# PV with both halves of V in one stationary tile, denominators from summed chunks, output tiles turned in their accumulator's bank

### What is the reference?

```python
scores = scale * np.matmul(q, k.transpose(0, 1, 3, 2))     # q, k, v: (4, 12, 448, 64)
scores = cap * np.tanh(scores / cap)
attn = np.exp(scores - max); attn = attn / (sum(attn) + 1e-09)
o = np.matmul(attn, v)
x = o.transpose(0, 2, 1, 3).reshape(1792, 768)
h = x @ w_in                                               # w_in: (768, 2048)
g = np.where(h > 0.0, h, np.exp(np.minimum(h, 0.0)) - 1.0)
return g @ w_out                                           # w_out: (2048, 768)
```

### What was edited?

- The stationary tile of PV in batches 1 to 3 is now [V high | V low], 128 columns, and is multiplied with the high and with the low probabilities. The upper 64 partitions of the product are copied out by ScalarE (`copy_low`), and VectorE adds the two halves (`add_parts`).
- The denominators no longer come out of PV: VectorE adds the four chunks of probabilities of a head (`sum_chunks`), ScalarE rounds the sum, VectorE takes the low rest, and four matmuls for a pair of heads with a half tile of ones add over the partitions (`denominators`). VectorE inverts straight from the accumulator.
- Output tiles are transposed back into the bank of their own accumulator, and the bank that this frees holds the denominators.
- The ELU takes two ScalarE operations (Relu, Exp) and one VectorE operation less.
- The gaps are filled anew: four hidden tiles to a head in the first four heads of a batch, then output tiles in quarters (12 matmuls each), one quarter to a gap.

```diff
+def quarters(first, count):
+    items = []
+    for n in range(first, first + count):
+        items.append(("y", n // 4, n % 4))
+        if n % 4 == 0 and n:
+            items.append(("yt", n // 4 - 1))
+    return items
 GAPS = (
-    [[[("h", 0), ("yt", -1)], [("h", 1)], [("h", 2)]]]
-    + [[[("h", t)], [("h", t + 1)], [("h", t + 2)]] for t in (3, 6, 9, 12)]
-    + [[[], [("h", 15)], []]]
-    + [[[("y", c, 0)], [("yt", c - 1)] if c else [], [("y", c, 1)]] for c in range(CO - 1)]
-    + [[[], [("yt", CO - 2)], [("y", CO - 1, 0), ("flush",), ("y", CO - 1, 1)]]]
+    [[[("yt", -1), ("h", 0)], [("h", 1)], [("h", 2), ("h", 3)]]]
+    + [[[("h", t)], [("h", t + 1)], [("h", t + 2), ("h", t + 3)]] for t in (4, 8, 12)]
+    + [[quarters(3 * n + u, 1) for u in range(3)] for n in range(7)]
+    + [[[], [], quarters(21, 2) + [("flush",)] + quarters(23, 1)]]
 )
...
             def prob_v(m):
...
-                    vh, vl = v_hi[i][:, c, :], v_lo[i][:, c, :]
-                    nc.tensor.matmul(o_ps[i][:, 0:S], vh, prob_hi[u][:, j, :], start=c == 0, stop=False)
-                    nc.tensor.matmul(o_ps[i][:, 0:S], vh, prob_lo[u][:, j, :], start=False, stop=False)
-                    last = nc.tensor.matmul(o_ps[i][:, 0:S], vl, prob_hi[u][:, j, :], start=False, stop=c == NT - 1)
+                    both = v_pair[i][:, c, :, :].rearrange("p a d -> p (a d)")
+                    nc.tensor.matmul(o_ps[i][:, 0:S], both, prob_hi[u][:, j, :], start=c == 0, stop=False)
+                    last = nc.tensor.matmul(o_ps[i][:, 0:S], both, prob_lo[u][:, j, :], start=False, stop=c == NT - 1)
                 last.then_inc(pv_done, 1)
+
+            def denominators(p):
+                pe.wait_ge(recip_ready, 2 * p)
+                for i in range(2):
+                    pe.wait_ge(sum_lo_ready, 2 * (p - PAIRS) + i + 1)
+                    nc.tensor.matmul(den_ps[:, 0:S], ones_half[i][:, :], sum_hi[i][:, :], start=i == 0, stop=False)
+                    last = nc.tensor.matmul(den_ps[:, 0:S], ones_half[i][:, :], sum_lo[i][:, :],
+                                            start=False, stop=i == 1)
+                last.then_inc(den_done, 1)
...
+            def round_sum(n):
+                act.wait_ge(sums_ready, 3 * (n - H + 1))
+                wait(act, den_done, (n - H) // 2)
+                nc.scalar.copy(sum_hi[n % 2][:, :], sums[:, :]).then_inc(sum_hi_ready, 1)
...
-                nc.scalar.activation(e_sb[t % 2][:, :], acc_ps[t % 2][:, 0:S], ACT.Exp).then_inc(e_ready, 1)
+                nc.scalar.activation(e[:, :], acc_ps[t % 2][:, 0:S], ACT.Relu, scale=-1.0).then_inc(neg_ready, 1)
+                act.wait_ge(neg_ready, a + 1)
+                nc.scalar.activation(e[:, :], e[:, :], ACT.Exp, scale=-1.0).then_inc(e_ready, 1)
...
+            def sum_chunks(m):
+                n, u = m // 2, m % 2
+                dve.wait_ge(prob_ready, m + 1)
+                if u == 0:
+                    wait(dve, sum_lo_ready, n - H)
+                    nc.vector.tensor_add(sums[:, :], prob[0][:, 0, :], prob[0][:, 1, :]).then_inc(sums_ready, 1)
+                else:
+                    for j in range(2):
+                        dve.wait_ge(sums_ready, 3 * (n - H) + j + 1)
+                        nc.vector.tensor_add(sums[:, :], sums[:, :], prob[1][:, j, :]).then_inc(sums_ready, 1)
+
+            def low_sum(n):
+                dve.wait_ge(sum_hi_ready, n - H + 1)
+                nc.vector.tensor_sub(sum_lo[n % 2][:, :], sums[:, :],
+                                     sum_hi[n % 2][:, :].bitcast(F32)).then_inc(sum_lo_ready, 1)
+
+            def add_parts(n):
...
+                nc.vector.tensor_add(x_raw[mine, p % PAIRS, :], o_ps[i][0:D, 0:S], o_lo[i][:, :]).then_inc(x_added, 1)
...
-                nc.vector.tensor_scalar(e[:, :], e[:, :], 1.0, -1.0, ALU.min, ALU.add).then_inc(elu_neg_ready, 1)
-                dve.wait_ge(elu_neg_ready, a + 1)
-                nc.vector.scalar_tensor_tensor(out=e[:, :], in0=acc_ps[t % 2][:, 0:S], scalar=0.0, in1=e[:, :],
-                                               op0=ALU.max, op1=ALU.add).then_inc(g_sum_ready, 1)
+                nc.vector.scalar_tensor_tensor(out=e[:, :], in0=e[:, :], scalar=-1.0, in1=acc_ps[t % 2][:, 0:S],
+                                               op0=ALU.add, op1=ALU.max).then_inc(g_sum_ready, 1)
```

More of the change, by code:

```diff
@@ L53, in chunk_of @@
         return item[1]
-    return KF + 2 * item[1] + item[2] if item[0] == "y" else None
+    return KF + 2 * item[1] + item[2] // 2 if item[0] == "y" else None
 def ahead(m, item, lead):
     w = chunk_of(item)
-    if w is None:
+    if w is None or item[0] == "y" and item[2] % 2:
         return None
@@ L96, in attention_feed_forward @@
         q_los = [sb(f"q_los{i}", [P, S], F32R) for i in range(2)]
-        v_hi = [sb(f"v_hi{i}", [T, NT, P], F32R) for i in range(2)]
-        v_lo = [sb(f"v_lo{i}", [T, NT, P], F32R) for i in range(2)]
+        v_pair = [sb(f"v_pair{i}", [T, NT, 2, D], F32R) for i in range(2)]
+        ones_half = [sb(f"ones_half{i}", [T, P], F32R) for i in range(2)]
         prob = [sb(f"prob{u}", [T, 2, S]) for u in range(2)]
@@ L102, in attention_feed_forward @@
         prob_lo = [sb(f"prob_lo{u}", [T, 2, S], F32R) for u in range(2)]
+        sums = sb("sums", [T, S])
+        sum_hi = [sb(f"sum_hi{i}", [T, S], F32R) for i in range(2)]
+        sum_lo = [sb(f"sum_lo{i}", [T, S], F32R) for i in range(2)]
+        o_lo = [sb(f"o_lo{i}", [D, S]) for i in range(2)]
         denom = [sb(f"denom{i}", [P, S]) for i in range(2)]
@@ L146, in attention_feed_forward @@
         denom_copied = sem("denom_copied")
+        sums_ready = sem("sums_ready")
+        sum_hi_ready = sem("sum_hi_ready")
+        sum_lo_ready = sem("sum_lo_ready")
+        den_done = sem("den_done")
+        o_lo_copied = sem("o_lo_copied")
+        x_added = sem("x_added")
         recip_ready = sem("recip_ready")
@@ L183, in turned_of @@
         def turned_of(n):
-            return yt_ps if n < H and n % 2 else qk_ps
+            return den_ps if n < H and n % 2 else t_ps
         def v_cols(i):
@@ L218, in load_v @@
                 else:
-                    wait(sp, v_ready, n - 1)
+                    wait(sp, v_ready, n - 1 - H)
                 sp.dma_start(v_nat[i][:, :, v_cols(i)], v_t[b, s]).then_inc(v_loaded[i], 16)
@@ L251, in weights @@
                 c = chunk_of(item)
-                if c is None:
+                if c is None or item[0] == "y" and item[2] % 2:
                     return
@@ L291, in _ @@
             for tiles, cols in ((CO - 1, slice(0, DM - P)), (CO, slice(DM - P, DM))):
-                sp.wait_ge(y_rows_ready, (B - 1) * CO + tiles + 1)
+                sp.wait_ge(y_rows_ready, (B - 1) * CO + tiles)
                 sp.dma_start(out_t[B - 1][:, :, cols], y_rows[:, :, cols]).then_inc(last_stored, 16)
@@ L306, in transpose_qk @@
                     src = qk_nat[i][:, c].rearrange("p a d -> p (a d)")
-                    last = nc.tensor.transpose(t_ps[:, c * T:(c + 1) * T], src, ident[0:T, 0:T])
+                    last = nc.tensor.transpose(turned[:, c * T:(c + 1) * T], src, ident[0:T, 0:T])
                 last.then_inc(qk_transposed, 1)
@@ L339, in prob_v_whole, with o_free @@
                 last.then_inc(pv_done, 1)
+            def o_free(n):
+                if n < H:
+                    wait(pe, denom_copied, n + 1)
+                else:
+                    pe.wait_ge(x_added, n - H + 1)
             def prob_v(m):
@@ L392, in hidden @@
                 weights_here(m, t)
+                if t < 2:
+                    wait(pe, y_rows_ready, m * CO - 1 + t)
                 if t == 0:
@@ L401, in hidden, with output @@
                     hidden_part(t, range(KI)).then_inc(chunk_done, 1)
[L403 to L412, removed]
+            def output(m, c, quarter):
+                w = KF + 2 * c + quarter // 2
+                if quarter % 2 == 0:
+                    weights_here(m, w)
+                if c == 0 and quarter == 0:
+                    pe.wait_ge(g_ready, m * KF + KF - 1)
+                if c == 0 and quarter == 3:
+                    pe.wait_ge(g_ready, (m + 1) * KF)
+                if quarter == 0 and c >= 2:
+                    pe.wait_ge(y_rows_ready, m * CO + c - 1)
+                at = quarter // 2 * HALF
+                first = quarter % 2 * QUARTER
+                last = product(acc_ps[c % 2], w, range(first, first + QUARTER), lambda a: g_hi[:, at + a, :],
+                               lambda a: g_lo[:, at + a, :], quarter == 0, quarter == 3)
+                if quarter % 2:
+                    last.then_inc(chunk_done, 1)
             def turn(m, c):
                 pe.wait_ge(y_copied, m * CO + c + 1)
-                pe.wait_ge(y_rows_ready, m * CO + c + 1)
                 for t in range(NT):
-                    last = nc.tensor.transpose(yt_ps[0:T, t * P:(t + 1) * P],
+                    last = nc.tensor.transpose(acc_ps[c % 2][0:T, t * P:(t + 1) * P],
```

(111 more changed lines are left out.)

38 lines of the change are left out of this document (21 added, 17 removed).

### What does the profiler show before the change?

The page is one execution under the profiler, slowest core; times in us unless marked ns, Lnnn a source line. Parts: engine busy times, 40 slices in busy tenths (PEclk is TensorE's granted clock), DMA queues, the critical chain, the costliest instruction groups (busy, mean ns, idle before and its releaser), DMA issues.

```text
span 737.8 us, 9494 instructions
## 1 busy us (share of the span) xinstructions
PE 718.2 (97%) x3566; PEld 634.6 (86%) x3566; DVE 491.1 (67%) x740; ACT 418.4 (57%) x547; POOL 87.9 (12%) x70
## 2 busy tenths in 40 slices
PE   8999799998999999999999999999999999999996
PEld 7655589997999899999999899999999999999995
DVE  3788799998654877798756578687956475553000
ACT  5988567787676646667665655666855551110000
POOL 3333332432323000000000000000000000000000
PEclk9999999999999999999999999999999999999999
DMA  5255368678667676556464466566545435666542
GB/s 126 62 145 133 110 199 269 230 254 252 224 208 248 189 216 189 189 175 209 161 193 148 146 182 203 154 200 194 193 147 175 157 126 209 216 226 238 221 171 76
DMA packets 118238, 135.90 MB, mean 184 GB/s; under 512 B 69328, under 2 KB 94352, under 8 KB 112048
## 3 DMA queue, kind: packets, MB, share of 16 engines
q1 hardware_dynamic: 117232, 131.16, 55.3%
q0 software_dynamic: 960, 4.13, 2.0%
HBM read 104.60 MB, written 30.67 MB: 183 GB/s over the span
## 4 chain that ended last, share of the span: by engine, by line
PE 91%; DMA 3%; ACT 2%; DVE 1%; SPq 1%; issue 1%; POOL 0%; ACTq 0%
PE acc_ps L362 21%; PE acc_ps L363 21%; PE acc_ps L364 21%; PE s_ps L322 4%; PE s_ps L323 4%; PE o_ps L337 4%; PE o_ps L352 4%; PE o_ps L353 4%; PE o_ps L354 4%; DMA qk_nat<-in_k 3%; PE qk_ps L307 2%; PE yt_ps L419 1%; SPq L211 1%; PE o_ps L445 1%; PE acc_ps L322 1%
## 5 line engine op out<-in xcount | busy, mean ns | idle before, releaser
L362 PE MATMUL acc_ps<-x_hi,w_pair 128*128 128x448 f32 x384 | 141.9, 370 | 2.9 <-DVE g_lo L687 2.2
L362 PE MATMUL acc_ps<-g_hi,w_pair 128*128 128x448 f32 x384 | 141.5, 369 | 0.0
L363 PE MATMUL acc_ps<-x_lo,w_pair 128*128 128x448 f32 x384 | 141.1, 368 | 0.0
L364 PE MATMUL acc_ps<-x_hi,w_pair 128*128 128x448 f32 x384 | 141.0, 367 | 0.0
L363 PE MATMUL acc_ps<-g_lo,w_pair 128*128 128x448 f32 x384 | 141.0, 367 | 0.0
L364 PE MATMUL acc_ps<-g_hi,w_pair 128*128 128x448 f32 x384 | 140.8, 367 | 0.0
L623 DVE TENSOR_TENSOR prob_lo<-prob,prob_hi 112x896 fp32r<-112x896 f32 x72 | 81.6, 1134 | 60.7 <-ACT prob_hi L516 60.7
L543 ACT ACTIVATE e_sb<-acc_ps 128x448 f32<-128x448 f32 x64 | 34.9, 545 | 115.4 <-PE acc_ps L364 115.4
L516 ACT CAST prob_hi<-prob 112x896 fp32r<-112x896 f32 x72 | 67.9, 943 | 50.4 <-PE o_ps L354 49.1
L508 ACT ACTIVATE prob<-prob,cap_sb 112x896 f32<-112x896 f32 x84 | 87.8, 1045 | 2.7
L505 ACT ACTIVATE prob<-s_ps,tanh_scale 112x896 f32<-112x896 f32 x78 | 78.6, 1008 | 12.1 <-PE s_ps L323 11.3
(11 more groups left out here) (69 smaller groups left out, 994.2 us busy)
## 6 DMA issues: line engine op xcount, KB each, us to landing
w_pair<-w_split SPq DMA_DIRECT2D x48, 768.0 KB, 4.8
w_pair<-w_split SPq DMA_DIRECT2D x36, 1024.0 KB, 5.0
w_split<-w_pair SPq DMA_DIRECT2D x16, 768.0 KB, 5.3
w_split<-w_pair SPq DMA_DIRECT2D x12, 1024.0 KB, 6.6
w_raw<-in_moe_w_in SPq DMA_DIRECT2D x16, 384.0 KB, 4.0
w_raw<-in_moe_w_out SPq DMA_DIRECT2D x12, 512.0 KB, 4.6
qk_nat<-in_q SPq DMA_DIRECT2D x48, 112.0 KB, 5.0
qk_nat<-in_k SPq DMA_DIRECT2D x48, 112.0 KB, 4.9
```

Of the source, the lines that this page charges most:

```text
L362: nc.tensor.matmul(acc[:, 0:S], wh, rows_hi(a), start=first and a == 0, stop=False)
L363: nc.tensor.matmul(acc[:, 0:S], wh, rows_lo(a), start=False, stop=False)
L364: last = nc.tensor.matmul(acc[:, 0:S], wl, rows_hi(a), start=False, stop=final and a == blocks[-1])
```

### How long did it take before?

| what | value |
| --- | --- |
| median of 3 runs | 737.82 us (737.81 to 738.93) |
| the profiled execution: its own time, its span | 739.68 us, 737.8 us |
| TensorE matmul busy | 718.2 us (97%), 3566 instructions |
| VectorE busy | 491.1 us (67%), 740 instructions |
| ScalarE busy | 418.4 us (57%), 547 instructions |
| chain of work that ended last | TensorE 91%, DMA 3%, ScalarE 2%, VectorE 1% |
| mean granted TensorE clock | 0.994 of full speed |

### Faster or slower?

Slower: a run takes 1.0% more time than it did.

The changed kernel takes 746.44 us (median of 4 runs, 745.04 to 748.05), against 738.38 us for the kernel before on the same chip: a ratio of 1.0103, with a 95% interval of 1.0087 to 1.012. It is slower by 8 us.

The account below looks back on a forecast made before the run. The prediction took TensorE to bound the kernel wherever the change acts: 72 matmuls fewer save 14 us, which alone gives 724 us. About 6 us of TensorE's waits make it 730 us, range 723 to 741 us.

Parts of the forecast that it names:

- Where TensorE is the path, 72 matmuls fewer are worth 14 us.: TensorE's path, batches 1 to 3: two matmuls fewer for each of 36 heads, about 0.195 us each, save 14 us.
- VectorE gains 1.9 us of work for a head.: VectorE, batches 1 to 3: five operations gained per head, a copy and some ELU work lost, 1.9 us more.
- TensorE will wait about 6 us in all.: Hidden-tile part and batch borders: TensorE waits about 6 us together, an estimate, with VectorE busy for 88% of a head.
- TensorE will wait in the part of a batch with the hidden tiles.: Hidden-tile part: VectorE, at 83% before, fills beyond 88%, ELUs come late; about 6 us together with the batch borders.
- TensorE will wait at the batch borders.: Batch borders: fewer matmuls follow the last head's reciprocals, so TensorE waits; about 6 us together with the hidden-tile part.
- The strongest way to the other side was that VectorE's waits for ScalarE's roundings do not shrink.: VectorE's order becomes the path as 43.1 us of waits stay; a head 0.6 us more, 759 us; chance of slower 0.15.

### Why was the prediction wrong?

The main cause of the slowdown is that VectorE, which was given the denominators' sums, became late, and TensorE waited for it. This happened at several points of the first batch of the change (batch 0's feed-forward layer beside batch 1's attention), where GpSimd's operations hold VectorE up, and at the end of every batch. With GpSimd's weight subtraction cut to a sliver the changed kernel fell from 746.4 to 730.0 us, 16.4 us, while the kernel before fell only by 6.3 us (738.1 to 731.9); with the three sums cut to a sliver instead, and GpSimd left as it was, it fell to 733.6 us.

- *Where TensorE is the path, 72 matmuls fewer are worth 14 us.* Right. Taken out of the kernel before by themselves, they were worth 12.8 us (725.35 against 738.14 us).
- *VectorE gains 1.9 us of work for a head.* Nearly right where nothing disturbs it: in the second batch its busy time went from 126.5 to 146.0 us, 1.6 us for each of 12 heads, in the third from 123.4 to 144.7 us, 1.8 us. In the first batch it went from 145.8 to 180.4 us, 2.9 us for a head. That the whole span has 68 us more, just 1.9 us for each of 36 heads, is luck: the three batches have 75 us more, and outside them 7 us went.
- *TensorE will wait about 6 us in all.* This is the step that failed. The change put about 21 us back on the path, the 8 us of slowdown and the 12.8 us of saving that they ate, some 14 us of it in the first batch: TensorE was idle for 15.4 us more in the three batches (22.0 for 6.6 us), and the rest is matmuls that took longer, at a granted clock of 0.96 instead of 0.98 in the first batch, a cost that the prediction has no term for. The 6 us had no working of their own; they rested on a VectorE at 88%, an average over stretches in the second and third batch. The first batch was not looked at on its own. There VectorE was busy for 145.8 of 183.4 us before the change, because GpSimd forms the low weights in that batch only, 58 us of work, and a rounding of VectorE from SBUF, or an operation on two SBUF tiles, that begins meanwhile waits until GpSimd's operation is over (a rounding of 0.29 us took 1.85 us). The added sums are of this kind: one that met such an operation took 2.1 to 2.6 us instead of 0.62 us. With GpSimd cut, VectorE's busy time in the first batch falls by 30.7 us in the changed kernel, by 16.2 us in the kernel before.
- The Trainium skill states such a rule in "SBUF — State Buffer", section "SBUF: two separate sides": VectorE and GpSimd arbitrate for one pair of SBUF ports, which goes whole to one instruction, and VectorE's operations with two SBUF inputs are among those that need it against a GpSimd operation that reads SBUF. By that rule, the trace agrees: in the first batch of the changed kernel the additions and subtractions of two SBUF tiles that began during a subtraction of GpSimd ended only after it (2.09 to 2.64 us for the first addition of a head instead of 0.62 us), and those with one input in an accumulator did not wait (617 ns in both batches).
- *TensorE will wait in the part of a batch with the hidden tiles.* Right in the first batch alone, where it waited four times for the ELU (7.3 us, for 2.2 us before). In the second and third batch it waited there only for the output rows of the batch before (0.9 and 1.1 us), although VectorE was given as much to do.
- *TensorE will wait at the batch borders.* Right as to the place, too small as to the size: the second and third batches should have been 4.7 us shorter and were 0.8 us shorter. The waits there are for the low sums, the output rows and the low probabilities, all VectorE's, which was busy for 19.2 of the 20 us at the end of the second batch (15.4 before), and for tanh and the copies of output tiles, ScalarE's. Filling the empty gap that TensorE waited in moved its wait on to the low probabilities (the kernel took 748.2 us). Shortening the three sums gave these two batches back 1.9 and 1.6 us, not half of what they had lost.
- *The strongest way to the other side was that VectorE's waits for ScalarE's roundings do not shrink.* The outcome came out on that side, but not in that way: these waits fell from 60.7 to 0.4 us over the span (and the 0.6 us for a head, on which its 759 us rest, were not worked out from any row). Where TensorE waited for it, VectorE was late because it was full or held by GpSimd. In the rest of the second batch it had slack, and waited 13.5 us for ScalarE's part of the ELU.

What stays open: with the sums and GpSimd's operations both cut and the quarter of an output tile moved into the empty gap, the changed kernel took 724.5 us, some 5 us above what the kernel before would take with the same cut of GpSimd and 72 matmuls fewer (731.9 - 12.8, an estimate). This remainder was not taken apart.

### What carries over to other kernels?

Before work is moved from a full engine to one with slack, read that engine's load in every stretch of the kernel, not as an average: a one-time job of another engine, here the forming of weights in the first batch, can use the slack up in one stretch. Compare the mean duration of the same operation between stretches; where it grows, look in the timeline whether the busy time holds a wait, since added operations of the same kind can bring more of it. A saving on TensorE is worth its matmuls only as long as whatever feeds it stays ahead at the narrowest places, here the batch in which GpSimd works and the end of each batch.

### What did the runs show of the hardware?

VectorE's wait for GpSimd is in no list of waits: it lies inside the recorded duration of the instruction. It hit only what began during a GpSimd operation, 23 instructions in the first batch of the changed kernel, and the size of the instruction hardly mattered: even an addition of 16 columns, 0.176 us as a median, took 2.379 us once in the run with the shortened sums.

A wait of TensorE cost more than its own length here. Towards the end of the first batch TensorE stood idle for 2.35 us until 265.57 us, and the matmuls after it came every 0.37 us instead of every 0.20 us until 272 us. Two stretches of 10 us of the changed kernel around this, by the same columns as the other stretches:

```profile
256.00:266.00 10.00, 7.65 (x37) 6.75 (x36) 9.74 (x15) 5.61 (x7) 0.59 (x1) 0.97 0.75 228
266.00:276.00 10.00, 9.86 (x39) 8.31 (x39) 7.96 (x12) 3.24 (x6) 0.00 (x0) 0.69 0.11 35
```

In the second TensorE is busy for 9.86 of 10 us and yet ends only 39 matmuls, at a mean granted clock of 0.69, between the full 2.4 GHz and 1.2 GHz. About 15 matmuls at 0.17 us more each are 2.6 us, an estimate from the distances in the timeline. The same followed the two other long waits of that batch: after 3.35 us until 93.64 us and 2.32 us until 156.43 us the clock was 0.83 in the 10 us around them. With all three edits the mean clock was 1.00 in all three batches.
